# Turning the next q and k tile at the end of TensorE's transpose block in a fused attention and mixture-of-experts kernel

## The diff under test

In a period, `turn_q(p+1)` and `turn_k(p+1)` move on PE from between the two `turn_probs` to the very end, behind `turn_probs(2p-1)`, which itself moves behind `column_steps`, `turn_o` and `route`. ACT copies the turned q and k at the start of the next period, ahead of its exponentials, and takes `exps(2p)` ahead of `copy_probs(2p-1)`. Because the banks now pass in the other order, `turn_q(n)` waits for the normalisation of tile n-3 (`normed` at n-2) where it waited for that of tile n-4, and `turn_k(n)` likewise for the routes; `turn_o` and `route` wait for one copy of q and k fewer. DVE's `column_steps` moves from the head of a period to the end of the one before.

```diff
--- before.py
+++ after.py
@@ -553,15 +553,18 @@
             copy_probs(1)
             exps(2)
             for p in range(2, NT - 1):
+                if p > 2:
+                    turn_q(p)
+                    turn_k(p)
                 if batch_at(2 * p, SOFT_AT) is not None:
                     soften(batch_at(2 * p, SOFT_AT))
                 exps(2 * p - 1)
                 copy_out(p - 2)
                 copy_probs(2 * p - 2)
-                turn_q(p + 1)
-                turn_k(p + 1)
+                exps(2 * p)
                 copy_probs(2 * p - 1)
-                exps(2 * p)
+            turn_q(NT - 1)
+            turn_k(NT - 1)
             exps(UNITS - 3)
             copy_out(NT - 3)
             soften(BATCHES - 2)
@@ -782,7 +785,6 @@
             mask(2)
             dve.wait_ge(consts, BATCHES + 5)
             for p in range(2, NT - 1):
-                column_steps(2 * p)
                 merge(2 * p - 1)
                 mask(2 * p - 1)
                 merge(2 * p)
@@ -793,7 +795,7 @@
                 invert(p - 2)
                 normalise(p - 2)
                 weigh_routes(p - 2)
-            column_steps(UNITS - 2)
+                column_steps(2 * p + 2)
             for m in range(UNITS - 3, UNITS):
                 merge(m)
                 mask(m)
@@ -979,7 +981,7 @@
             def turn_q(n):
                 R = rows_of(n)
                 pe.wait_ge(q_ld[n % 2], 16 * (n // 2 + 1))
-                wait(pe, normed, n - 3)
+                wait(pe, normed, n - 2)
                 for a in range(PAIRS):
                     ins = pe.transpose(ps_a[:, a * P:a * P + R], q_in[0:R, n % 2, 2 * a:2 * a + 2, :].rearrange(
                         "p h d -> p (h d)"), ident[0:R, 0:R])
@@ -989,8 +991,8 @@
                 R = rows_of(n)
 
                 pe.wait_ge(k_ld[n % 2], 16 * (n // 2 + 1))
-                wait(pe, route_step, n - 3)
-                m = 2 * n - 2
+                wait(pe, route_step, n - 2)
+                m = 2 * n
                 if batch_at(m, GMAX_AT) is not None:
                     pe.wait_ge(gmax_ready, batch_at(m, GMAX_AT) + 1)
                 if batch_at(m, SHIFT_AT) is not None:
@@ -1067,7 +1069,7 @@
             def turn_o(n):
                 R = rows_of(n)
                 pe.wait_ge(ot_copied, n + 1)
-                pe.wait_ge(q_copied, min(n + 4, NT))
+                pe.wait_ge(q_copied, min(n + 3, NT))
                 wait(pe, normed, n)
                 for c in range(KC):
                     ins = pe.transpose(ps_a[0:R, c * P:(c + 1) * P], o_t[:, c, 0:R], ident[:, :])
@@ -1076,7 +1078,7 @@
             def route(n):
                 R = rows_of(n)
                 pe.wait_ge(ot_copied, n + 1)
-                pe.wait_ge(k_copied, min(n + 4, NT))
+                pe.wait_ge(k_copied, min(n + 3, NT))
                 wait(pe, route_step, n)
                 if n == 0:
                     pe.wait_ge(phi_in, 32)
@@ -1090,14 +1092,14 @@
             def turn_max(g):
                 pe.wait_ge(part_step, sum(group(g)))
                 if g < BATCHES - 1:
-                    pe.wait_ge(k_copied, TILES * g + 9)
+                    pe.wait_ge(k_copied, TILES * g + 8)
                 pe.transpose(max_bank(g)[:, 0:P], partmax[:, :, :].rearrange("p a s -> p (a s)"), ident[:, :])\
                   .then_inc(cmax_turned, 1)
 
             def spread_max(g):
                 pe.wait_ge(gmax_ready, g + 1)
                 if g < BATCHES - 1:
-                    pe.wait_ge(k_copied, TILES * g + 10)
+                    pe.wait_ge(k_copied, TILES * g + 9)
                 pe.matmul(max_bank(g)[:, 0:SLOTS], gmax[:, 0, g % 2:g % 2 + 1].broadcast_to([P, P]),
                           ident[:, 0:SLOTS], start=True, stop=True).then_inc(cmax_spread, 1)
 
@@ -1106,7 +1108,7 @@
                 pe.wait_ge(softened, g + 1)
                 pe.wait_ge(normed, first + tiles + (g == BATCHES))
                 if g < BATCHES - 1:
-                    pe.wait_ge(k_copied, min(TILES * g + 11, NT))
+                    pe.wait_ge(k_copied, min(TILES * g + 10, NT))
                     pe.wait_ge(route_step, TILES * g + 7 + (g == BATCHES - 2))
                 for n in range(first, first + tiles):
                     t, R = n % TILES, rows_of(n)
@@ -1165,12 +1167,12 @@
                 attend(2 * p - 4)
                 attend(2 * p - 3)
                 turn_probs(2 * p - 2)
-                turn_q(p + 1)
-                turn_k(p + 1)
-                turn_probs(2 * p - 1)
                 column_steps(p)
                 turn_o(p - 2)
                 route(p - 2)
+                turn_probs(2 * p - 1)
+                turn_q(p + 1)
+                turn_k(p + 1)
 
             scores(UNITS - 3)
             scores(UNITS - 2)
```

## What the kernel has to compute

```python
scores = scale * np.matmul(q, k.transpose(0, 1, 3, 2))
mask = (rel >= 0) & (rel < 128)                      # rel = query position - key position
scores = np.where(mask, scores + bias[None], -1000000000.0)
attn = np.exp(scores - np.max(scores, axis=-1, keepdims=True))
attn = attn / (np.sum(attn, axis=-1, keepdims=True) + 1e-09)
x = np.matmul(attn, v)                               # laid out as (2304, 512)
# soft mixture of experts
logits = x @ phi                                     # (2304, 32)
d = softmax over tokens of logits;  slot_input = d.T @ x
slot_out[e] = np.maximum(slot_input[e] @ w1[e], 0.0) @ w2[e]
x = (softmax over slots of logits) @ slot_out
# gated projection
h = x @ w_in
out = (h * np.clip(h + 3.0, 0.0, 6.0) / 6.0) @ w_out
```

## The kernel as it stood

| | |
|---|---|
| median of 3 executions | 418.05 us (416.99 to 418.28) |
| the profiled execution, its own time | 416.9 us |
| its span in the profile | 415.2 us |
| granted TensorE clock | 0.999 |
| PE busy | 400.7 us (97%) |
| PE weight load busy | 322.3 us (78%) |
| DVE busy | 242.2 us (58%) |
| ACT busy | 211.6 us (51%) |
| POOL busy | 48.2 us (12%) |
| chain that ended last | PE 84%, ACT 8%, DVE 3%, issue 2%, DMA 2% |

### Its profile

One profiled execution on the slowest core, in us unless ns is written; L12 is line 12 of the kernel. 1 busy time (PEld: TensorE's weight loads), 2 busy tenths in 40 slices (PEclk: granted clock), 3 DMA queues, 4 the chain that ended last, 5 costly groups with the idle time before them and its releaser, 6 DMA issues.

```text
span 415.2 us, 10044 instructions
## 1 busy us (share of the span) xinstructions
PE 400.7 (97%) x3616; PEld 322.3 (78%) x3616; DVE 242.2 (58%) x716; ACT 211.6 (51%) x610; POOL 48.2 (12%) x97
## 2 busy tenths in 40 slices
PE   8799999999999899999999999999999999999996
PEld 6688778877878775447788888888888888888885
DVE  4688877888797675215695444444544444454532
ACT  4978786878687710004584343433434343434341
POOL 2234142233214310100000000000000000000000
PEclk9999999999999999999999999999999999999999
DMA  9989999798999898999501010010101000010101
GB/s 174 257 223 264 279 228 282 213 244 247 243 270 242 285 310 320 388 386 397 200 2 51 2 51 0 9 41 0 51 0 51 0 25 25 0 51 0 51 0 52
DMA packets 76165, 61.39 MB, mean 148 GB/s; under 512 B 57952, under 2 KB 57952, under 8 KB 76128
## 3 DMA queue, kind: packets, MB, share of 16 engines
q1 hardware_dynamic: 74032, 60.37, 49.2%
q10 hardware_dynamic: 2096, 0.52, 0.7%
HBM read 56.16 MB, written 4.72 MB: 147 GB/s over the span
## 4 chain that ended last, share of the span: by engine, by line
PE 84%; ACT 8%; DVE 3%; issue 2%; DMA 2%; SPq 0%; DVEq 0%; ACTq 0%
PE probs_turned L1333 23%; PE out_turned L1333 22%; PE scores L1030 5%; ACT probs L526 4%; PE scores L1319 4%; PE routes L1086 4%; PE scores L1228 3%; PE scores L1253 3%; PE probs_turned L1042 3%; PE turns L1073 2%; PE out_turned L1058 2%; PE out_turned L1062 2%; DVE scores L685 2%; DMA k_in<-in_k_dram 1%; PE probs_turned L1373 1%
## 5 line engine op out<-in xcount | busy, mean ns | idle before, releaser
L923 DVE SCALAR_TENSOR_TENSOR g<-u,scores 128x512 f32<-128x512 f32 x71 | 48.8, 688 | 97.5 <-ACT u L603 97.4
L608 ACT ACTIVATE g_hi<-g 128x512 fp32r<-128x512 f32 x71 | 45.0, 634 | 110.0 <-PE out_turned L1333 109.9
L526 ACT ACTIVATE probs<-probs,rowmin 128x128 f32<-128x128 f32 (+1 forms) x160 | 62.6, 398 | 23.8 <-DVE rowmin L695 23.8
L1333 PE MATMUL probs_turned<-w_out_hi,g_hi 128*128 128x512 f32 x136 | 53.9, 396 | 0.0
L1333 PE MATMUL probs_turned<-w_out_lo,g_hi 128*128 128x512 f32 x136 | 53.1, 395 | 0.0
L1333 PE MATMUL probs_turned<-w_out_hi,g_lo 128*128 128x512 f32 x136 | 53.0, 390 | 0.0
L1333 PE MATMUL out_turned<-w_out_hi,g_lo 128*128 128x512 f32 x136 | 52.9, 389 | 0.0
L1333 PE MATMUL out_turned<-w_out_hi,g_hi 128*128 128x512 f32 x136 | 52.9, 389 | 0.0
L1333 PE MATMUL out_turned<-w_out_lo,g_hi 128*128 128x512 f32 x136 | 52.3, 389 | 0.0
L929 DVE TENSOR_TENSOR g_lo<-g,g_hi 128x512 fp32r<-128x512 f32 x71 | 48.6, 685 | 2.0 <-ACT g_hi L608 2.0
L603 ACT ACTIVATE u<-scores 128x512 f32<-128x512 f32 x71 | 41.4, 583 | 0.6 <-PE scores L1319 0.6
(11 more groups left out here) (193 smaller groups left out, 632.1 us busy)
## 6 DMA issues: line engine op xcount, KB each, us to landing
weight_ring<-in_moe_w_dram SPq DMA_DIRECT2D x30, 1024.0 KB, 7.8
out_dram<-y SPq DMA_DIRECT2D x18, 256.0 KB, 2.0
weight_ring<-in_moe_w_out_dram SPq DMA_DIRECT2D x8, 512.0 KB, 12.8
q_in<-in_q_dram SPq DMA_DIRECT2D x15, 256.0 KB, 4.7
k_in<-in_k_dram SPq DMA_DIRECT2D x14, 256.0 KB, 4.9
v_in<-in_v_dram SPq DMA_DIRECT2D x11, 256.0 KB, 4.2
weight_extra<-in_moe_w_dram SPq DMA_DIRECT2D x2, 1024.0 KB, 8.0
weight_ring<-in_moe_w_in_dram SPq DMA_DIRECT2D x8, 256.0 KB, 10.5
```

Source lines behind the costliest of these rows:

```text
L526: act.activation(probs[0:R, m % 2, h, :], probs[0:R, m % 2, h, :], ACT.Exp, bias=rowmin[0:R, m % 2, h:h + 1], scale=-1.0, accum_out=rsum[0 ...
L608: act.activation(g_hi[:, p % 2, :], g_sb[:, p % 4, :], ACT.Copy).then_inc(ghi_ready, 1)
L923: dve.scalar_tensor_tensor(out=g_sb[:, p % 4, :], in0=u_sb[:, p % 2, :], scalar=6.0, in1=bank[p % 4], op0=ALU.min, op1=ALU.mult).then_inc( ...
L1333: return pe.matmul(bank[4 + kk][:, :], g[:, p % 2, i * CHUNK + kk * P:i * CHUNK + (kk + 1) * P], w[:, c, :], start=(p == 0 and i == 0 and ...
```

## Measured

New time over old: 1.025, so slower.

| | before | after |
|---|---|---|
| median | 418.0 us (416.99 to 418.28) | 427.86 us (427.42 to 429.88) |
| ratio to before | | 1.025 (1.0213 to 1.0286) |
| profiled execution, its own time | 416.9 us | 427.42 us |
| its span | 415.2 us | 425.7 us |
| granted TensorE clock | 0.999 | 1.0 |

A forecast was written before the change was run, and what follows sets the result against it. The attention loop's limit differed by period: PE alone in short ones before, a closed loop of about 7.3 us after. Short periods +7 us and softmax periods about 0 made 418 + 7 = 425 us, 8 in 10 within 420 to 430 us.

The forecast's parts named there:

- Direction and main cause: Whole kernel: slower by over 0.3%, chance 0.83, because the turn of q waits for DVE's normalisation in the same period.
- closed loop: Attention loop: DVE's round, normalisation, turns of q and k, then the next scores starting DVE's next round; about 7.3 us.
- Short periods: Attention loop, periods without softmax steps: about eight gain 0.9 us each, +7 us, as next scores start later.
- Softmax periods: Attention loop: first step about 0, second +0.35 us, the two longest with slot sums -0.6 us each; together about 0.
- forecast relief: Softmax periods: outputs and routing no longer wait for ACT's copies of q and k; the two longest lose some 0.6 us each.
- Passed through to the end: After the attention loop: weights are gated by its end, so the delay reaches the kernel's end, 418 + 7 = 425 us.
- counter-case: Attention loop: early normalisation drops periods to PE's 6.4 us plus slot sums, saving about 6 us: 412 us; faster by over 0.3%: 0.11.

## Looking back

### Why the forecast was right, and which of its terms were off

**Direction and main cause: right.** The forecast was a closed loop: the turn of q, now last, waits until VectorE has normalised the output turned earlier in the same period, because both use one bank, and the next scores, which start VectorE's next round, wait for that turn. Measured, the kernel went from 418.0 to 427.86 us. In its chain VectorE's share rose from 3% to 14%. In 14 of the 17 periods of the attention loop TensorE waited for the normalisation ahead of the turn of q, 6.1 us in sum; before the change nothing waited for it.

Two tests bear this out. In the first, two kernels had the same instructions in the same order, with VectorE weighing the routes ahead of normalising where the change normalises first. They took 437.27 us where output and q shared the bank, and 426.09 us where the output was turned into another. In the second, the output had its own bank and VectorE took both the weighing and its softmax step ahead of the normalisation, so that no turn of q or k waited for the normalisation. This kernel took 422.3 us. Taking the wait away thus gave back 5.6 of the 9.9 us by the medians, or 6.2 us by the ratios to the kernel before (1.025 and 1.0102).

**The remaining 4 us or so: not foreseen as a term.** With that wait gone, plain periods (those without a softmax step) took 7.0 to 7.25 us and not the 6.4 to 6.8 us of before. In the ordinary ones the chain ran from ScalarE's exponentials over its copy of the attention output to the turn of that output, and then through five steps of TensorE in a row: that turn, the routing, a turn of probabilities, and the turns of q and of k. Before, the turns of q and k, which depend on none of this, ran while TensorE would have waited for that copy. With q turned ahead of the output again this wait vanished and one of like size appeared ahead of the turn of k, for VectorE to read the routes: 423.66 us, no gain. So moving q and k last makes TensorE wait in one place or another.

The three periods in which a batch's first tile is scored are different. They held 2.3 us of what remained in the profiled execution, and no wait for the copy of the output stands in their chain. Their two groups of scores took 0.4 us longer than before, with a wait of up to 0.19 us between them for ScalarE's copy of k, which the change put at the head of the period. The turn of k, behind a wait of 0.03 us, took 0.63 us where it had taken 0.44 us in unbroken work. So the place of ScalarE's copies carries part of the loss too; how much of the 4 us in all was not isolated.

**Short periods, forecast eight times 0.9 us, +7: undersized.** There are nine, and they added 9.4 us. The first of the loop gave 0.2 us. The five other ordinary ones went from between 6.4 and 6.8 us to 7.5 us, 0.8 to 1.0 us each, where a loop of 7.3 us had been forecast. In the one from 75.07 us the normalisation ended 6.3 us into the period, as forecast. But the turn of q started only 0.14 us later and took 0.63 us, where 0.45 us had been read from rows of unbroken work. The three in which a batch's first tile is scored gave 1.5 us each. There `scores(2p-1)` is only 16 short products, and `scores(2p)` must wait for ScalarE's copy of k, which the change put at the head of the period. The timeline of the changed kernel:

```profile
82.48 0.67 PE L1032 MATMUL scores<-k_t,q_t 64*64 64x64 f32 x16
82.64 0.59 ACT L504 ACTIVATE k_t<-routes 128x512 f32<-128x512 f32 x1
...
83.34 0.88 PE L1032 MATMUL scores<-k_t,q_t 64*64 64x192 f32 x16 [0.19 <-issue]
...
86.95 0.29 DVE L698 CUSTOM_DVE_ANT_0 probs<-scores,bias 128x128 f32<-128x128 f32 x1 [0.47 <-PE probs_turned L1044]
```

The copy ends at 83.23 us and the second scores start at 83.34 us. Everything on TensorE behind them, up to the turn of the probabilities, comes later by that wait, and VectorE waits 0.47 us for that turn before its second mask. So in these periods the closed loop runs through ScalarE's copy as well.

**Softmax periods, forecast about 0 together: +1.5 us.** The forecast said about 0, +0.35 and -0.6 us for the three kinds; they came out at +0.2, +0.6 and -0.45 us each, for three, three and two periods. The forecast relief, as the outputs no longer wait for ScalarE's copies of q and k, shows in the longest ones, 8.7 to 8.2 us, but there are only two of those.

**Passed through to the end: right.** The loop grew by 10.9 us, the first expert product started 10.8 us later, and the span grew by 10.5 us.

**The counter-case, 412 us if VectorE reached the normalisation early enough:** it did not. The reciprocal, which the normalisation needs, ended 5.6 us into a plain period of the changed kernel, and the normalisation started as soon as it had. With the normalisation out of the way the plain periods still took 7.0 to 7.25 us and not TensorE's 6.4 us.

The Trainium skill, "Perfetto Trace Analysis", section "Optimizing Tensor Performance", under "Matmuls", advises that independent matmul groups rotate through different PSUM banks, so that emptying one overlaps the next group's products. This case agrees where the bank was the last wait: 11.2 us between the pair that differs in the bank alone. But a bank of its own for the output made good only part of the loss: with it and the weighing first 1.8 us, with VectorE's softmax step also ahead of the normalisation 5.6 us (427.86 to 422.3 us). Order also decides what fills the other waits.

The Trainium skill, "Perfetto Trace Analysis", section "Identifying the Most-Contended Engine", warns that matmul busy time is no good measure of how near TensorE is to its limit. The trace agrees: the same 3616 products show 400.7 us of busy time before and 404.8 us after, and PE is 97% and 95% busy, a difference far easier to overlook than the 10.9 us that the loop grew.

### What to carry to other kernels

When an engine's in-order work is moved behind work that shares a buffer with it, list the reader that must first empty the buffer, and follow that reader's own order back to the start of the round: if it leads to the engine's previous round, you have a closed loop, and its sum is the new period where no other path is longer. Independent steps standing between dependent ones are not idle order. They can cover a wait, and moving 0.45 us of them cost 0.4 to 0.5 us in each round here, on average, although no work was added. Compare against the shortest periods, which have the least slack, and not against the average.

### What the runs showed that I had not expected

TensorE's round has little slack in any of three waits: for ScalarE's copy of the output, for its copies of q and k, and for VectorE's reading of the banks. Each came to the fore in one of the kernels tried. Moving only the turn of one unit's probabilities on TensorE and one copy on ScalarE, with q and k left in place, cost 6.5 us (424.65 us against 418.19 us). In the plain periods the trace put the resulting wait of 0.30 to 0.37 us down to "issue" and not to the copy that ended just ahead of it, so such a row has to be read beside the other engines' rows.
